# Routing a mixture of experts: experts carried as a running maximum, counts scanned before the product, tile rows in halves

**Profile.** One profiled execution on the slowest core, in us unless ns is written; L12 is line 12 of the kernel. 1 busy time (PEld: TensorE's weight loads), 2 busy tenths in 40 slices (PEclk: granted clock), 3 DMA queues, 4 the chain that ended last, 5 costly groups with the idle time before them and its releaser, 6 DMA issues.

```text
span 534.3 us, 9124 instructions
## 1 busy us (share of the span) xinstructions
PE 510.2 (95%) x2900; PEld 430.4 (81%) x2901; DVE 331.9 (62%) x644; ACT 258.9 (48%) x548; POOL 147.0 (28%) x197
## 2 busy tenths in 40 slices
PE   8699999998599999999999999979999999999997
PEld 7587888885478888888888888859889889988985
DVE  3378777775757156547392984755468459549691
ACT  3475767663026254738273865566362352443410
POOL 7047000712023222222222232303152243323400
PEclk9799999999589999999999999999999999999999
DMA  9967557693018239375665794211002001100101
GB/s 161 265 172 173 118 116 174 202 340 122 1 61 295 99 98 309 127 270 174 219 230 182 253 399 175 80 59 61 0 1 98 20 0 51 66 0 1 61 0 59
DMA packets 71859, 70.72 MB, mean 132 GB/s; under 512 B 51008, under 2 KB 51024, under 8 KB 71824
## 3 DMA queue, kind: packets, MB, share of 16 engines
q1 hardware_dynamic: 66016, 54.80, 34.2%
q0 software_dynamic: 3824, 12.35, 6.5%
q10 hardware_dynamic: 1984, 3.15, 1.8%
HBM read 58.74 MB, written 11.54 MB: 132 GB/s over the span
## 4 chain that ended last, share of the span: by engine, by line
PE 89%; DVE 5%; SPq 2%; DMA 1%; issue 1%; ACT 1%; DVEq 0%; ACTq 0%
PE bank_a L1610 10%; PE bank_a L1612 10%; PE bank_a L1611 10%; PE bank_c L1610 8%; PE bank_c L1612 8%; PE bank_c L1611 8%; PE bank_b L1612 4%; PE bank_b L1611 4%; PE bank_b L1610 4%; PE bank_b L1462 4%; PE bank_c L1476 4%; PE bank_c L1475 3%; PE bank_b L1653 3%; PE bank_t L1452 3%; PE bank_t L1415 2%; PE bank_a L1452 2%
## 5 line engine op out<-in xcount | busy, mean ns | idle before, releaser
L1261 DVE TENSOR_TENSOR w_lo<-mix_w,w_hi 128x1024 fp32r<-128x1024 f32 x64 | 74.7, 1218 | 0.0
L854 ACT ACTIVATE w_hi<-mix_w 128x1024 fp32r<-128x1024 f32 x64 | 64.2, 1057 | 12.9 <-issue 12.9
L774 ACT ACTIVATE region<-region,neg_max 128x256 f32<-128x256 f32 (+1 forms) x96 | 46.3, 483 | 34.9 <-DVE neg_max L1023 34.9
L1610 PE MATMUL bank_c<-w_hi,hid_hi 128*128 128x512 f32 x128 | 52.8, 412 | 0.0
L1610 PE MATMUL bank_a<-w_hi,xe_hi 128*128 128x512 f32 x128 | 51.4, 402 | 0.5 <-DVE xe_lo L1265 0.5
L1047 DVE COPY region<-bank_b 128x512 f32<-128x512 f32 (+1 forms) x48 | 30.9, 644 | 32.3 <-PE bank_b L1462 30.4
L1612 PE MATMUL bank_a<-w_hi,xe_lo 128*128 128x512 f32 x128 | 50.0, 391 | 0.0
L1612 PE MATMUL bank_c<-w_hi,hid_lo 128*128 128x512 f32 x128 | 50.0, 391 | 0.0
L1611 PE MATMUL bank_a<-w_lo,xe_hi 128*128 128x512 f32 x128 | 49.9, 390 | 0.0
L1611 PE MATMUL bank_c<-w_lo,hid_hi 128*128 128x512 f32 x128 | 49.8, 389 | 0.0
L1610 PE MATMUL bank_a<-x_hi,w_hi 128*128 128x384 f32 x128 | 44.4, 347 | 3.1 <-DVE x_lo L1343 3.0
(11 more groups left out here) (296 smaller groups left out, 1216.1 us busy)
## 6 DMA issues: line engine op xcount, KB each, us to landing
mix_w<-in_moe_w SPq DMA_DIRECT2D x64, 512.0 KB, 5.7
region<-in_q SPq DMA_DIRECT2D x16, 192.0 KB, 3.7
region<-in_k SPq DMA_DIRECT2D x16, 192.0 KB, 4.0
region<-in_v SPq DMA_DIRECT2D x16, 192.0 KB, 2.8
x_rows<-x_tok POOLq DMA_DIRECT2D x4, 768.0 KB, 5.4
out<-region SPq DMA_DIRECT2D x12, 256.0 KB, 2.1
region<-y_tokens ACTq DMA_DIRECT2D x9, 256.0 KB, 2.8
mix_w<-in_moe_w_k SPq DMA_DIRECT2D x4, 512.0 KB, 6.6
```

Of the source, the lines that this page charges most:

```text
L774: nc.scalar.activation(src, src, ACT.Exp, bias=neg_max[:, c:c + 1], scale=-1.0, accum_out=row_sum[:, c:c + 1]).then_inc(probs_ready, 1)
L854: nc.scalar.activation(w_hi[s][:, piece(n)], raw[:, piece(n)], ACT.Copy).then_inc(w_hi_split, 1)
L1261: tt(w_lo[s][:, piece(n)], raw[:, piece(n)], w_hi[s][:, piece(n)], ALU.subtract).then_inc(w_split[n], 1)
L1610: mm(out, lhs[0], rhs[0], start=first, stop=False)
```

**Timings so far.**

| What | Value |
|---|---|
| median of 3 runs | 535.08 us (534.84 to 535.63) |
| the profiled execution's own time | 535.96 us |
| its span | 534.3 us |
| mean granted TensorE clock | 0.974 |
| PE busy (TensorE matmul) | 510.2 us, 95% |
| PEld busy (TensorE weight load) | 430.4 us, 81% |
| DVE busy (VectorE) | 331.9 us, 62% |
| ACT busy (ScalarE) | 258.9 us, 48% |
| POOL busy (GpSimd) | 147.0 us, 28% |
| chain that ended last | PE 89%, DVE 5%, DMA queue of SyncE 2%, the rest small |

**Task.**

```python
logits = np.einsum('bsd,de->bse', x, w_gate)
local_gate = 1.0 / (1.0 + np.exp(-np.einsum('bsd,de->bse', x, w_local).squeeze(-1)))
for b in range(B):
    prev_e = -1
    for s in range(S):
        fresh_e = int(np.argmax(logits[b, s]))
        if s == 0 or local_gate[b, s] < 0.5:
            e = fresh_e
        else:
            e = prev_e if prev_e >= 0 else fresh_e
        prev_e = e
        p = softmax(logits[b, s])
        h = np.maximum(x[b, s] @ w1[e], 0.0)
        out[b, s] = p[e] * (h @ w2[e])
```

**Modification.** The expert of a token with a choice of its own is coded as 8 times its position plus the expert, other tokens have 0, and one running maximum replaces the two multiply-and-add scans; across rows, a product with the triangle `earlier` and a maximum replace two turnings, a scan and a turning back. The expert is read from the code's lowest three bits. The running counts over the 12 columns (`r_upto`) are scanned from the one-hots before the products rather than from their result, and a third product sums them into the ranks. The row one-hots (`pick`) are made column by column with a scalar operand from a bf16 iota. The turned rows of a tile lie in two PSUM banks and are copied, subtracted and consumed in halves. The filler `keep_busy` writes to another bank.

```diff
...
         r_tmp = part(NT, E)
-        r_hot = part(NT, E)
+        r_hot = part(E, NT)
+        r_rank = part(E, NT)
         e_iota = part(E)
...
         first_tok = part(NT)
-        keep_new = part(2, NT)
-        rows_new = part(P)
-        rows_keep = part(P)
-        rows_loc = part(P)
+        fresh = part(NT)
+        code = part(NT)
+        rows_run = part(P)
         rows_e = part(P)
-        ends = part(2 * NT)
-        carry = part(NT + 1)
+        ends = part(NT)
         carry_col = part(1)
         expert = part(NT)
+        e_pos = part(NT, E)
+        not_before = part(P)
         r_cnt = part(E)
-        r_count = part(E, NT)
         r_upto = part(E, NT)
...
         in_tile = mix_w[:, at_words:at_words + NT * MAPS].rearrange("p (j t) -> p j t", j=NT)
-        slot_iota = mix_w[:, at_words + NT * MAPS:at_words + NT * MAPS + P]
+        slot_iota = bf16_at("slot_iota", [P], (at_words - SLOT_W + NT * MAPS + 7) // 8 * 8)
         assert at_words + NT * MAPS + P <= SLOT_W + WR_W
...
         SPLIT_EVERY = 2
+        X_HALF = D // 2
+
+        def x_half_bank(half):
+            return bank_t[:, half, 0:X_HALF]
...
                            allow_small_or_imprecise_dtypes=True).then_inc(iotas_done, 1)
-            nc.gpsimd.iota(slot_iota, base=0, pattern=[[1, P]], channel_multiplier=0,
+            nc.gpsimd.iota(slot_iota[:, :], base=0, pattern=[[1, P]], channel_multiplier=0,
                            allow_small_or_imprecise_dtypes=True).then_inc(iotas_done, 1)
             nc.gpsimd.memset(y_out, 0.0).then_inc(out_cleared, 1)
+            nc.gpsimd.iota(e_pos, base=8, pattern=[[8 * P, NT], [1, E]], channel_multiplier=8,
+                           allow_small_or_imprecise_dtypes=True).then_inc(iotas_done, 1)
+            nc.gpsimd.memset(not_before, -1.0).then_inc(iotas_done, 1)
             nc.gpsimd.memset(first_tok, 0.0).then_inc(iotas_done, 1)
             nc.gpsimd.memset(r_go_on, 1.0).then_inc(iotas_done, 1)
-            pool.wait_ge(iotas_done, 21)
+            pool.wait_ge(iotas_done, 23)
+            nc.gpsimd.affine_select(out=not_before, in_=not_before, compare_op=ALU.is_ge, fill=0.0,
+                                    base=0, pattern=[[-1, P]], channel_multiplier=1).then_inc(iotas_done, 1)
             nc.gpsimd.memset(r_go_on[:, :, 0:1], 0.0).then_inc(iotas_done, 1)
...
                 if t:
-                    pool.wait_ge(xin_turned, t)
+                    pool.wait_ge(xin_turned, 2 * t)
                 pool.indirect_dma_start(out=x_in, out_offset=None, in_=x_rows,
...
                     store_y(t)
-                    pool.wait_ge(xin_turned, t + 2)
+                    pool.wait_ge(xin_turned, t * 2 + 4)
                     nc.gpsimd.tensor_copy(row_now[:, :], rows_i[:, bass.ds(t + 3, 1)]).then_inc(row_set, 1)
...
             def set_x_hi(t):
-                act.wait_ge(xin_turned, t + 1)
-                nc.scalar.activation(xe_hi[:, :], bank_t[:, 0, :], ACT.Copy).then_inc(x_hi_set, 1)
+                for half in range(2):
+                    cols = slice(half * X_HALF, (half + 1) * X_HALF)
+                    act.wait_ge(xin_turned, t * 2 + (half + 1))
+                    nc.scalar.activation(xe_hi[:, cols], x_half_bank(half), ACT.Copy).then_inc(x_hi_set, 1)
...
-            ahead(nc.vector.memset(rows_e[0:NT, :], 0.0))
-            ahead(nc.vector.memset(carry[0:1, :], 0.0))
-
             def sum_logits(g):
...
             dve.wait_ge(logits_done, 4)
-            dve.wait_ge(iotas_done, 23)
-
-            fresh = keep_new[:, 0, :]
+            dve.wait_ge(iotas_done, 26)
+
             ahead(ts(fresh, lg[:, :, E:E + 1].rearrange("p j o -> p (j o)"), GATE_EDGE, None, ALU.is_le))
...
             ahead(tt(fresh, fresh, first_tok, ALU.max))
-            link(tt(r_ls, lg[:, :, 0:E], col(r_max), ALU.subtract))
-            nc.vector.sem_inc(ls_set, 1)
-
-            link(ts(r_tmp, r_ls, 0.0, -float(E), ALU.is_ge, ALU.mult))
-            link(tt(r_tmp, r_tmp, row(e_iota), ALU.add))
+            link(tt(r_tmp, lg[:, :, 0:E], col(r_max), ALU.is_equal))
+            link(stt(out=r_tmp, in0=r_tmp, scalar=-float(CODES), in1=e_pos, op0=ALU.mult, op1=ALU.add))
             link(nc.vector.tensor_reduce(out=expert, in_=r_tmp, op=ALU.min, axis=AX_X))
-            link(stt(out=keep_new[:, 1, :], in0=expert, scalar=float(E), in1=fresh, op0=ALU.add, op1=ALU.mult))
-            link(ts(fresh, fresh, -1.0, 1.0, ALU.mult, ALU.add))
+            link(stt(out=code, in0=expert, scalar=float(CODES), in1=fresh, op0=ALU.add, op1=ALU.mult))
             nc.vector.sem_inc(kn_set, 1)
+            tt(r_ls, lg[:, :, 0:E], col(r_max), ALU.subtract).then_inc(ls_set, 1)
             dve.wait_ge(kn_turned, 1)
-            rows_kept = bank_b[0:NT, 0, 0:P]
-            ahead(nc.vector.tensor_copy(rows_new[0:NT, :], bank_b[0:NT, 0, P:2 * P]))
-            link(nc.vector.tensor_tensor_scan(rows_keep[0:NT, :], rows_kept, rows_e[0:NT, :], 1.0, ALU.mult, ALU.add))
-            link(nc.vector.tensor_tensor_scan(rows_loc[0:NT, :], rows_kept, rows_new[0:NT, :], 0.0, ALU.mult, ALU.add))
-            nc.vector.sem_inc(ends_set, 1)
+            link(nc.vector.tensor_tensor_scan(rows_run[0:NT, :], ones[0:NT, :], bank_b[0:NT, 0, 0:P], 0.0, ALU.mult, ALU.max))
+            ts(ends[0:NT, :], ident[0:NT, 0:NT], rows_run[0:NT, P - 1:P], None, ALU.mult).then_inc(ends_set, 1)
...
             link(nc.vector.reduce_sum(r_den, r_exp, AX_X))
-            link(ts(r_den, r_den, 1e-9, None, ALU.add))
-            dve.wait_ge(ends_turned, 1)
-            link(nc.vector.tensor_copy(ends[0:1, :], bank_b[0:1, 1, 0:2 * NT]))
-            link(nc.vector.tensor_tensor_scan(carry[0:1, 1:NT + 1], ends[0:1, 0:NT], ends[0:1, NT:2 * NT], 0.0, ALU.mult, ALU.add))
-            nc.vector.sem_inc(carry_set, 1)
+            ahead(ts(r_den, r_den, 1e-9, None, ALU.add))
+            dve.wait_ge(ends_done, 1)
+            link(nc.vector.reduce_max(carry_col[0:NT, :], bank_b[0:NT, 1, 0:NT], AX_X))
+            ts(rows_e[0:NT, :], rows_run[0:NT, :], carry_col[0:NT, 0:1], None, ALU.max).then_inc(rows_set, 1)
             link(nc.vector.reciprocal(r_den, r_den))
-            dve.wait_ge(carry_turned, 1)
-            link(nc.vector.tensor_copy(carry_col[0:NT, :], bank_b[0:NT, 0, 0:1]))
-            link(stt(out=rows_e[0:NT, :], in0=rows_keep[0:NT, :], scalar=carry_col[0:NT, 0:1], in1=rows_loc[0:NT, :], op0=ALU.mult, op1=ALU.add))
-            nc.vector.sem_inc(rows_set, 1)
             link(tt(r_prob, r_exp, col(r_den), ALU.mult))
             dve.wait_ge(expert_turned, 1)
-            link(tt(r_hot, row(e_iota), col(bank_b[:, 1, 0:NT]), ALU.is_equal))
+            link(nc.vector.tensor_copy(slot_i[:, :], bank_b[:, 1, 0:NT]))
+            link(ts(slot_i[:, :], slot_i[:, :], 7, None, ALU.bitwise_and))
+            link(tt(r_hot, e_iota.rearrange("p (e o) -> p e o", o=1).to_broadcast([P, E, NT]),
+                    slot_i[:, :].rearrange("p (o j) -> p o j", o=1).to_broadcast([P, E, NT]), ALU.is_equal))
             nc.vector.sem_inc(hot_set, 1)
-
-            link(tt(r_prob, r_prob, r_hot, ALU.mult))
-            ahead(nc.vector.reduce_sum(tok_p[:, :], r_prob, AX_X))
+            nc.vector.tensor_tensor_scan(r_upto.rearrange("p e j -> p (e j)"), r_go_on.rearrange("p e j -> p (e j)"),
+                                         r_hot.rearrange("p e j -> p (e j)"), 0.0, ALU.mult, ALU.add).then_inc(upto_set, 1)
+
+            link(tt(r_prob, r_prob, r_hot.rearrange("p e j -> p j e"), ALU.mult))
+            link(nc.vector.reduce_sum(tok_p[:, :], r_prob, AX_X))
             dve.wait_ge(small_in, 64)
             ahead(ts(mu_rest[:, :, :], mu_sb[:, :, :], -1.0, 1.0, ALU.mult, ALU.add))
+            link(nc.vector.tensor_copy(tok_parts[:, 0, :], tok_p[:, :]))
             dve.wait_ge(ranks_done, 1)
-            link(nc.vector.tensor_copy(r_count, bank_c[:, 1, 0:NT * E].rearrange("p (j e) -> p e j", j=NT)))
-            link(nc.vector.tensor_tensor_scan(r_upto.rearrange("p e j -> p (e j)"), r_go_on.rearrange("p e j -> p (e j)"),
-                                              r_count.rearrange("p e j -> p (e j)"), 0.0, ALU.mult, ALU.add))
-            ahead(tt(r_count, r_upto, r_count, ALU.subtract))
-
-            link(ts(tiles_i[:, :], r_upto[:, :, NT - 1:NT].rearrange("p e o -> p (e o)"), float(P - 1), None, ALU.add))
+            link(ts(tiles_i[:, :], bank_c[:, 1, 0:E], float(P - 1), None, ALU.add))
             link(ts(tiles_i[:, :], tiles_i[:, :], 7, None, ALU.arith_shift_right))
...
-            link(stt(out=r_tmp, in0=row(r_start), scalar=float(P), in1=bank_c[:, 0, 0:NT * E].rearrange("p (j e) -> p j e", j=NT),
-                     op0=ALU.mult, op1=ALU.add))
-            link(tt(r_tmp, r_tmp, r_count.rearrange("p e j -> p j e"), ALU.add))
-            link(tt(r_tmp, r_tmp, r_hot, ALU.mult))
-            link(nc.vector.reduce_sum(slot_f, r_tmp, AX_X))
```

(59 more changed lines are left out.)

**Outcome.** The kernel needs nearly the same time, 0.42% less.

The changed kernel takes 533.45 us, the median of 20 runs (528.62 to 536.58), and the kernel before, timed beside it, 535.65 us (532.72 to 537.52, 20 runs). The ratio is 0.9958 with a 95% interval of 0.9943 to 0.9974: faster by 0.42%, or 2.2 us, where 3.7 us were forecast. One of the changed kernel's runs (536.58 us) was slow and is left out of the ratio, which compares fast runs. The profiled execution took 533.64 us, with a span of 531.9 us and the same mean clock of 0.974 as before.

What follows compares the result with a forecast made beforehand. The prediction took the chain of waits between VectorE and TensorE in the routing as the bound; savings of 3.3 us up to the rows' cast plus 0.4 us at the loop gave 3.7 us, likeliest 531.4 us, range 530.2 to 533.1.

Steps and rivals of the forecast that it cites:

- the links saved ahead of the turning of the codes: Routing, up to the first copy of the turned rows: two small links and one of two turnings go, about 0.6 us gained.
- the price of the third product: Routing, from the one-hots to the counts: TensorE needs 1.6 us, and a third product adds some 0.2 us.
- the price of the row one-hots: Routing: three one-hot instructions take 1.89 us, twelve short ones at about 0.1 us each should take 1.2 us, 0.6 us less.
- the gain of the halves: Entry of the tile loop: the second half overlaps, 0.4 us more gained, held there by the four filler products.
- the carry and the links behind the counts: Routing: 0.9 us gained from the turned rows to the one-hots, 1.2 us from copy, scan and two links behind the counts.
- one cast less: Routing, before the rows are cast: one cast fewer on the path, 0.2 us gained.
- The clock: TensorE leaves its lower clock between 150 and 152 us; coming back later relative to the work loses up to 1 us.
- The rival of a dearer tile loop: Tile loop: TensorE waits 0.3 us for halves in each of some 17 tiles, 5 us, ending at 536.5 us; no own chance.

**Why the prediction was right in direction and too high in size.**

**The main cause of the measured gain is two shortened pieces of the serial exchange between VectorE and TensorE in the routing.** The stage meant here runs from VectorE's first gate comparison to TensorE's first product of the tile loop; it took 22.95 us before and 20.95 us changed. One running maximum and one small product, for two scans and a carry's round trip, shorten the stretch from VectorE's first operation on the turned rows to the expert one-hots from 3.51 to 2.31 us. Counts scanned ahead of the products shorten the stretch from the one-hots to the row one-hots from 6.29 to 5.66 us. With both put back and the rest of the change kept, the kernel took 535.67 us beside 535.46 us of the kernel before (ratio 0.9996, 0.9981 to 1.0012). Put back one at a time they cost 1.20 us and 0.70 us in their stretches. TensorE works 140.00 of 140 us in the loop that follows, and in the eight traces the span ends 380.14 to 380.80 us after the first product, so a shorter routing ends the kernel about as much earlier: 2.0 us by the stage, 2.2 us by the medians.

**The forecast of 3.7 us failed in four of its terms.** They are the links saved ahead of the turning of the codes, the price of the third product, the price of the row one-hots and the gain of the halves; each follows with what was measured in its place.

**Right in kind: the carry and the links behind the counts.** The forecast took 0.9 us for the carry's stretch, and 1.20 us were gained, a third more. It took 1.2 us for the copy, the scan and two more links behind the counts, and 1.16 us were measured. In these traces a dependent link on VectorE starts about 0.2 us after the one before it for 8 elements and 0.29 us for 96 (a scan over 96 took 0.39 us), and summing these spacings came within 0.04 us behind the counts.

**Wrong: the code's two links before the first turning, 0.6 us forecast, 0.00 measured.** VectorE did save them: from the gate comparison to the end of the code's last link it took 2.07 us before (the codes were ready at 133.27) and 1.49 us after (131.64). But TensorE turned the codes 2.89 us after its previous work in both traces, so that the codes lay ready for 0.5 us before and for 1.1 us changed. What ends last there is TensorE's way out of the branch around the window pass. With its routing products moved inside that branch, the turning came 0.11 us after the codes, a gap of 2.83 us stood behind the products, and the stage fell from 20.95 to 19.94 us (the time, 533.32 us over 5 runs, does not tell this microsecond from none). In the profile before, the idle time of 2.89 us was put down to VectorE's last link and looked like an ordinary wait. The Trainium skill, in "Runtime: NRT & Kernel Launch", section "Instruction fetch mechanics", says that a taken branch to a target outside the instructions at hand stalls the engine until they are fetched; the traces agree. One packet of a DMA queue of the kind "instruction" runs in the gap of all seven traces with the products behind the branch; it went with the branch's end when that moved; and the gap was 2.89 us with a packet of 0.93 us and 3.09 us with one of 1.13 us. The view does not say whose queue it is, and no run took the fetch away. The 1.44 to 1.48 us between the packet's end and the turning are not explained.

**Wrong: the third product, 0.2 us forecast, 0.53 measured.** The added product, which gives the counts, has only 8 columns, but the one behind it starts 0.36 us later (136.38 to 136.74). The other 0.16 us lie behind the last product: VectorE's first use of the counts comes 0.83 us after its start, where it was 0.67 us before. Why that is longer stays open.

**Wrong: the row one-hots, 0.8 us forecast with one cast less, 0.06 measured.** The forecast priced the twelve short instructions at 0.1 us each. Twelve instructions of 128 columns start 0.163 us apart (2.04 less 0.246 us, over 11); the three of 512 start 0.60 us apart, 0.151 us for the same 128 columns. So the short two-byte form is no faster for an element here. With the wide form put back alone, the stretch to the cast of the row lists was 2.62 us for 2.77, so the columns lose 0.15 us, and the cast moved off the path gives 0.2 us back. That TensorE's products start earlier buys nothing, because four small casts and subtractions of the shares stand between the one-hots and the cast of the row lists on VectorE. Operations of 12 elements that do not wait for each other start 0.08 to 0.09 us apart in these traces; no row of 128 elements supported the 0.1 us. The Trainium skill, in "VectorE: DVE Perf Modes", section "The perf-mode tier table (the rule you actually need)", gives a `tensor_scalar` with two-byte data in SBUF four times the base rate, for 2048 elements; the 0.163 us here show that at 128 columns this is not what an instruction costs, and no run here tells the rate from the fixed part.

**Wrong: the halves at the loop's entry, 0.4 us forecast, 0.11 measured.** The first product followed the first tile's turning by 2.06 us before and by 1.87 to 2.03 us in the traces with halves. I had named the four filler products behind the turning as what would hold the rest; with one for four the distance was 1.95 us and TensorE idled 1.07 us, so they do not. In five of the seven traces with halves the product came 2.72 to 2.74 us after VectorE's last operation on the step lists, whatever the fillers and the turning did (2.80 us with the products inside the branch, 3.08 us where the gather landed late). So TensorE's own way from the step lists into the loop is what is left, and it stays open what in it takes the time.

**The clock, held out as a risk of up to 1 us, cost nothing that shows.** The risk was that it comes back later relative to the work, and it did: some 1.3 us ahead of the loop's first product for some 2.9 us before (estimates from the mean clocks of 0.61 in the window 149:150 and, before, 0.88 in 151:152). In the changed kernel the granted clock was 0.50 from 143 to 149 us and 1.00 from 150 us on, by windows of 1 us, before the loop's first product at 151.10. The fillers at that clock held the first tile's turning a little, which the chain of waits of the changed kernel shows; before, TensorE idled 0.28 us between the fillers and that turning.

```profile
143.65 2.47 PE bank_c L1613 x5
146.12 0.98 PE bank_b L1627 x36
147.10 2.33 PE bank_c L1613 x5
149.43 0.44 PE bank_t L1598 x2
```

By the timeline the turning began 5.33 us after the cast of the row lists, where it was 5.25 us before and in four of the other traces. But the first product came 7.20 us after that cast in this trace, and 7.20 or 7.21 us in four others with halves, with the clock back earlier or later and with a shorter filler too; it was 7.28 us with the products inside the branch and 7.55 us with the carry put back, where the gather landed late.

**The rival of a dearer tile loop did not come.** It had TensorE waiting for the halved copies in each tile, 5 us in all. Over 140 us of the loop TensorE stayed busy for 140.00 us, while VectorE's busy time rose from 84.87 to 85.53 us, and the seven traces with halves took 380.14 to 380.80 us from the first product to the end for 380.15 us before.

The terms that missed add up: 0.6 + 0.33 + 0.04 + 0.74 + 0.29 us too much, less 0.3 us too little for the carry, is 1.7 us, the distance from 3.7 to the measured 2.0. The median of 533.45 us lies 0.35 us above the range's upper end of 533.1 us. The kernel before moved by more than that: its median over 20 runs is 535.65 us, 0.57 us above the 535.08 us over three runs that the range was built on. So it is the gain, 2.2 us for 3.7, and not the distance to the range, that tells how far off the terms were.

**What to carry to other kernels.**

In a stage where two engines answer each other, divide it at the points of exchange and price each stretch apart; a link saved ahead of an exchange pays only if the other engine is there. When an engine's idle time stays the same while the work it is said to wait for shrinks (2.89 us here before and changed), look for something of its own, such as the end of a branch, and for packets of an instruction queue in the gap, and move that to a place where the engine idles anyway. Price a small instruction by the spacing of instructions of the same form and length, not by that of the smallest ones in the trace.

**What the runs showed of the hardware.**

- TensorE ran no product for 2.83 to 3.09 us at the end of the branch around the window pass, in every trace of this study. With the routing products inside the branch the wait that had stood at its old end was 1.91 us, for the codes alone. A packet of 0.02 MB of an instruction queue lies at the branch's end in all eight traces, and in the seven with the branch ending ahead of the turning the gap was the packet's 0.93 to 1.13 us plus 1.92 to 1.96 us. No other branch was measured.
- A float32 product of 128 by 128 with 8 columns put the next one 0.36 us later, at a granted clock of 0.50; the one of 96 columns before it took 0.54 us from start to start. A twelfth of the columns took two thirds of the time.
- The granted clock came back twice under the fillers in two of three traces. In the changed kernel it was 1.00 from 140 to 142 us, 0.50 from 143 to 149 us and 1.00 from 150 us for good; with the carry put back 1.00 from 143 to 145 us, 0.50 from 146 and 1.00 from 149 us for good; with the products inside the branch it came back once, at 146 us. TensorE had stood idle for 1.24 us ahead of the row-list products in the first of these and for 0.67 us in the second. In all of them the loop's first product (151.10, 152.81 and 149.96 us) ran at 1.00.
